# Converting the next expert's weights behind a tile's own work, and choosing layer two's first expert early

**Trace summary.** The page is one execution under the profiler, slowest core; times in us unless marked ns, Lnnn a source line. Parts: engine busy times, 40 slices in busy tenths (PEclk is TensorE's granted clock), DMA queues, the critical chain, the costliest instruction groups (busy, mean ns, idle before and its releaser), DMA issues.

```text
span 1057.6 us, 18804 instructions
## 1 busy us (share of the span) xinstructions
PE 968.1 (92%) x5357; PEld 819.4 (77%) x5358; DVE 611.5 (58%) x1595; ACT 395.6 (37%) x722; POOL 173.4 (16%) x259
## 2 busy tenths in 40 slices
PE   4999999999478999999999998628999999999995
PEld 3999999998467888888888886527888888888883
DVE  6766666566569787896987968675222225222221
ACT  3655555554253334433352524125222225222220
POOL 1282000000022111111111111012211122112110
PEclk9999999999579999999999998858999999999997
DMA  9898664520235243351551315035111113111110
GB/s 152 209 272 172 131 142 98 120 59 31 96 125 194 79 160 118 127 201 40 200 188 58 119 40 189 30 98 169 53 50 40 40 42 118 40 40 43 46 40 8
DMA packets 138519, 110.41 MB, mean 104 GB/s; under 512 B 101887, under 2 KB 114223, under 8 KB 138352
## 3 DMA queue, kind: packets, MB, share of 16 engines
q1 hardware_dynamic: 127440, 74.51, 26.4%
q0 software_dynamic: 11040, 35.42, 10.2%
HBM read 87.36 MB, written 23.33 MB: 105 GB/s over the span
## 4 chain that ended last, share of the span: by engine, by line
PE 85%; DVE 6%; issue 3%; DMA 2%; ACT 1%; SPq 1%; DVEq 1%; POOL 0%; ACTq 0%; POOLq 0%
PE PS L1118 28%; PE PS L1098 27%; PE PS L325 8%; PE PS L303 7%; PE PS L1106 4%; PE PS L313 4%; PE PS L268 2%; PE PS L1087 2%; PE PS L289 2%; DMA stage<-in_moe_w_dram 1%; PE PS L280 1%; DVE val L870 1%; DVE W L1223 0%; ACT W L1188 0%; DMA k_rows<-in_k_dram 0%
## 5 line engine op out<-in xcount | busy, mean ns | idle before, releaser
L1118 PE MATMUL PS<-W,hT_high 128*128 (+1 forms) x880 | 285.6, 406 | 11.1 <-DVE hT_low L1283 11.1
L1098 PE MATMUL PS<-W,xT_high 128*128 (+1 forms) x880 | 279.6, 399 | 8.4 <-DVE xT_low L1214 8.3
L1118 PEld LDWEIGHTS PS<-W,hT_high 128*128 128x128 f32 x880 | 164.2, 192 | 48.2 <-issue 8.5
L1098 PEld LDWEIGHTS PS<-W,xT_high 128*128 128x128 f32 x880 | 163.1, 190 | 41.0 <-DVE xT_low L1214 5.3
L1118 PE MATMUL PS<-W,hT_low 128*128 (+1 forms) x440 | 176.1, 400 | 0.0
L1098 PE MATMUL PS<-W,xT_low 128*128 (+1 forms) x440 | 173.5, 394 | 0.0
L1234 DVE CUSTOM_DVE_ANT_0 products<-y,gate_columns 128x512 f32<-128x512 f32 x236 | 148.6, 686 | 0.0
L1200 ACT ACTIVATE hT_high<-PS 128x512 fp32r<-128x512 f32 x110 | 59.7, 595 | 216.9 <-PE PS L1106 216.9
L1194 ACT ACTIVATE h<-PS 128x512 f32<-128x512 f32 x110 | 64.5, 596 | 199.6 <-PE PS L1098 199.6
L1214 DVE TENSOR_TENSOR xT_low<-PS,xT_high 128x512 fp32r<-128x512 f32 x57 | 39.3, 690 | 160.0 <-ACT xT_high L1180 156.5
L538 ACT ACTIVATE pbuf<-biased_scores,nmax 128x256 f32<-128x256 f32 (+1 forms) x192 | 87.3, 488 | 106.8 <-DVE nmax L425 105.4
(11 more groups left out here) (224 smaller groups left out, 1057.6 us busy)
## 6 DMA issues: line engine op xcount, KB each, us to landing
stage<-in_moe_w_dram SPq DMA_DIRECT2D x80, 512.0 KB, 5.1
mixed<-y POOLq DMA_DIRECT2D x30, 256.0 KB
q_rows<-in_q_dram SPq DMA_DIRECT2D x32, 192.0 KB, 3.8
k_rows<-in_k_dram SPq DMA_DIRECT2D x32, 192.0 KB, 4.2
v_rows<-in_v_dram SPq DMA_DIRECT2D x32, 192.0 KB
attended<-x_rows SPq DMA_DIRECT2D x16, 384.0 KB, 3.3
v_before<-in_v_dram SPq DMA_DIRECT2D x32, 150.0 KB
stage<-in_moe_w_dram POOLq DMA_DIRECT2D x8, 512.0 KB, 8.8
```

The source lines that it names most:

```text
L1098: last = pe.matmul(t.PS[:, f, :], lhs[:, c, :], t.W[:, bass.ds(w + part, 512)], start=c == 0 and n == 0, stop=c == KD - 1 and n == 2)
L1118: last = pe.matmul(t.PS[:, 2, :], lhs[:, c, :], t.W[:, bass.ds(off + (c * D + part), D)], start=c == 0 and n == 0, stop=c == KF - 1 and n ...
```

**Old kernel.**

| | before |
|---|---|
| median of three runs | 1060.11 us |
| the profiled execution | 1059.44 us, span 1057.6 us |
| TensorE matmuls busy | 968.1 us (92%) |
| VectorE busy | 611.5 us (58%) |
| ScalarE busy | 395.6 us (37%) |
| mean granted TensorE clock | 0.956 |
| share of the chain that ended last | PE 85%, DVE 6%, issue 3%, DMA 2%, ACT 1% |

**Task.**

```python
def _moe2_ref(x, modality_id, w_gate, modality_bias, w1, w2):   # layer 1; layer 0 is the same without the bias
    N, D = x.shape                                              # 3072, 512; F = 1024, E = 8
    logits = x @ w_gate + modality_bias[modality_id]
    e_idx = np.argmax(logits, axis=1)
    ...
    gate_w = probs[np.arange(N), e_idx]
    out = np.zeros((N, D), dtype=np.float32)
    for e in range(E):
        mask = e_idx == e
        if not mask.any():
            continue
        h = np.maximum(x[mask] @ w1[e], 0.0)
        out[mask] = gate_w[mask, None] * (h @ w2[e])
    return out

def reference(**kwargs):
    attn_out = _attn_ref(**attn_kwargs)          # B, H, S, D = 4, 8, 768, 64
    x = np.ascontiguousarray(attn_out.transpose(0, 2, 1, 3)).reshape(B * S, H * D)
    x = _moe_ref(x=x, **moe_kwargs)
    return _moe2_ref(x=x, **moe2_kwargs)
```

**Change tried.** Chunks 0 to 3 of the next set are converted at the end of an expert's first tile, behind the split of its hidden rows, and chunks 4 to 7 after the expert's last tile. `first_choice` runs at the start of layer 0 and in the first tile of every expert of layer 0 but the last; the load of layer 1's first set waits for the last of these choices, and its chunks 4 to 7 are converted at the start of layer 1. There, two of the five products by which the value table is filled (`other_values`) come after the first tile's input split. VectorE reads the first expert's bounds before it takes the values, and the first expert stands outside of the loop. In layer 1's routing the matmul on `star` follows the counting matmuls.

```diff
@@ routing
+    ahead_of_rows = 6 if layer else groups
...
-        for g in range(3, groups):
+        for g in range(3, ahead_of_rows):
+            dve.tensor_tensor(group(g), group(2), slots(vals[g]), ALU.mult).then_inc(st.valued, 1)
+
+    def other_values(dve):
+        for g in range(ahead_of_rows, groups):
             dve.tensor_tensor(group(g), group(2), slots(vals[g]), ALU.mult).then_inc(st.valued, 1)
@@ mixture
-            j = j + eng.value_load(t.na_i[0:1, 0:1], min_val=1, max_val=E)
+            j = eng.value_load(t.na_i[0:1, 0:1], min_val=1, max_val=E) + j
+        elif isinstance(j, int):
+            return (j % 2) * 2 * WBUF, (j + 1) % 2 * 2 * WBUF
@@ experts
-    def experts(eng, tile):
-        def one(j, split):
-            first, end = span(eng, j)
+    def experts(eng, tile, late_weights, ahead=None):
+        def one(j, m, bounds):
+            first, end = bounds
             _, other = halves(eng, j)
-            tile(first, j, other, split)
+            tile(first, j, other, m)
             more = eng.snap(end - first)
             with eng.If(more > 1):
                 with eng.Fori(first + 1, end) as i:
                     tile(i, j, other, None)
+            if m is st:
+                late_weights(j, other)
         n = active(eng)
+        bounds = span(eng, 0)
+        if ahead is not None:
+            ahead()
         with eng.If(n > 1):
-            with eng.Fori(0, n - 1) as j:
-                one(j, st)
-        one(eng.snap(n - 1), after)
+            one(0, st, bounds)
+            with eng.If(n > 2):
+                with eng.Fori(1, n - 1) as j:
+                    one(j, st, span(eng, j))
+        j = eng.snap(n - 1)
+        one(j, after, span(eng, j))
@@ sync
-            sp.wait_ge(s.star_known, 3)
+            sp.wait_ge(s.star_known, 3 * n)
+            hold(sp, s.passed_sp)
@@ scalar, tile
             x_high(i + 1)
-            if m is not None:
-                w_high(m, j, other, range(0, KD))
             for f in range(2):
                 act.wait_ge(st.h_turned, 2 * i + f + 1)
                 act.activation(t.hTh[...], t.PS[:, 3 + f, :], ACT.Copy).then_inc(st.h_high, 1)
             if m is not None:
-                w_high(m, j, other, range(KD, NCH))
+                w_high(m, j, other, range(0, KD))
+
+        def late_weights(j, other):
+            w_high(st, j, other, range(KD, NCH))
+        if layer:
+            late_weights(-1, halves(act, 0)[0])
         x_high(0)
@@ vector, tile
             x_low(i + 1)
-            if m is not None and m is not st:
-                first_choice()
             weigh_y(i, range(E // 2, E))
             move_logits(i)
-            if m is not None:
-                w_low(m, j, other, range(0, KD))
             gate_y(i)
             ...                                   # the split of the hidden rows
             weigh_y(i + 1, range(0, E // 2))
+            if layer == 0 and m is st:
+                first_choice(j + 1)
             if m is not None:
-                w_low(m, j, other, range(KD, NCH))
+                w_low(m, j, other, range(0, KD))
+
+        def late_weights(j, other):
+            w_low(st, j, other, range(KD, NCH))
+
+        def ahead():
+            take_values(dve)
+            ...
         x_low(0)
-        take_values(dve)
-        ...
-        experts(dve, tile)
+        if layer:
+            other_values(dve)
+            late_weights(-1, halves(dve, 0)[0])
+        else:
+            first_choice(0)
+        experts(dve, tile, late_weights, ahead)
```

More of the change, by code:

```diff
@@ L753, in routing @@
     group = lambda g: val[:, 0:nt, g, :]
+    vals = {3: t.col_b[:, 5 if layer else 2, 0:nt], 4: t.gate3[:, 0, 0:nt], 5: t.gate3[:, 1, 0:nt],
+            6: t.gate3[:, 2, 0:nt], 7: t.col_b[:, 6, 0:nt]}
+    ahead_of_rows = 6 if layer else groups
     within, total = t.PS[:, 0, 0:nt * E], t.PS[:, 1, 1:1 + nt * E]
@@ L803, in find_rows @@
         else:
+            dve.wait_ge(st.counted, 2)
             link(dve, dve.tensor_tensor(t.te[:, 0, :], t.te[:, 0, :], star, ALU.max))
@@ L866, in find_rows @@
             dve.wait_ge(s.modality_chain, 3)
-        vals = {3: t.col_b[:, 5 if layer else 2, 0:nt], 4: t.gate3[:, 0, 0:nt], 5: t.gate3[:, 1, 0:nt],
-                6: t.gate3[:, 2, 0:nt], 7: t.col_b[:, 6, 0:nt]}
-        for g in range(3, groups):
+        for g in range(3, ahead_of_rows):
+            dve.tensor_tensor(group(g), group(2), slots(vals[g]), ALU.mult).then_inc(st.valued, 1)
+    def other_values(dve):
+        for g in range(ahead_of_rows, groups):
             dve.tensor_tensor(group(g), group(2), slots(vals[g]), ALU.mult).then_inc(st.valued, 1)
@@ L908, in count_and_rows @@
     def count_and_rows(pe):
[L909 to L912, removed]
         pe.wait_ge(st.chosen, 1)
@@ L915, in count_and_rows @@
         pe.matmul(total, t.ones[:, :], chosen.rearrange("p (i e) -> p e i", e=E), start=True, stop=True).then_inc(st.counted, 1)
+        if layer:
+            pe.matmul(t.PS[:, 2, 2 * MAXT:2 * MAXT + 2 * E], t.ones[:, :],
+                      t.star[:, :, :].rearrange("p a e -> p (a e)"), start=True, stop=True).then_inc(st.counted, 1)
         pe.wait_ge(st.placed, 1)
@@ L933, in sum_values @@
         last.then_inc(st.tabled, 1)
-    return find_rows, take_values, exps_and_rows, count_and_rows, sum_values
+    return find_rows, other_values, take_values, exps_and_rows, count_and_rows, sum_values
 DQ = NQ * D // E
@@ L956, in spread_gate2, with mixture @@
     act.wait_ge(s.wg2_spread, 2)
-def mixture(t, s, layer, w1, w2, next_w1, next_w2, src, dst, take_values, sum_values):
+def mixture(t, s, layer, w1, w2, next_w1, next_w2, src, dst, other_values, take_values, sum_values):
     st = s.moe[layer]
@@ L1202, in tile @@
             if m is not None:
-                w_high(m, j, other, range(KD, NCH))
+                w_high(m, j, other, range(0, KD))
[3 more added lines that the diff above has]
+            late_weights(-1, halves(act, 0)[0])
         x_high(0)
-        experts(act, tile)
+        experts(act, tile, late_weights)
     def vector(dve):
@@ L1251, in move_logits, with first_choice @@
                .then_inc(st.logits_moved, 1)
-        def first_choice():
+        def first_choice(k):
             now = t.logits2[:, 2, :]
+            if not isinstance(k, int) or k:
+                dve.wait_ge(s.star_known, 3 * k)
             best, rank, picked = t.star_f[:, 0:1], t.star_f[:, 1:2], t.star_f[:, 3:3 + E]
             dve.reduce_max(best, now, AX.X).then_inc(s.star_chain, 1)
-            dve.wait_ge(s.star_chain, 1)
+            dve.wait_ge(s.star_chain, 4 * k + 1)
             dve.scalar_tensor_tensor(picked, now, best, t.rank_e[:, :], ALU.is_ge, ALU.mult)\
                .then_inc(s.star_chain, 1)
-            dve.wait_ge(s.star_chain, 2)
+            dve.wait_ge(s.star_chain, 4 * k + 2)
             dve.reduce_max(t.star_f[:, 2:3], picked, AX.X).then_inc(s.star_chain, 1)
-            dve.wait_ge(s.star_chain, 3)
+            dve.wait_ge(s.star_chain, 4 * k + 3)
             dve.tensor_scalar(rank, t.star_f[:, 2:3], 1.0, None, ALU.max).then_inc(s.star_chain, 1)
-            dve.wait_ge(s.star_chain, 4)
+            dve.wait_ge(s.star_chain, 4 * k + 4)
             dve.tensor_scalar(t.star_i[:, :], rank, -1.0, float(E), ALU.mult, ALU.add).then_inc(s.star_known, 1)
@@ L1286, in tile @@
             weigh_y(i + 1, range(0, E // 2))
+            if layer == 0 and m is st:
+                first_choice(j + 1)
             if m is not None:
-                w_low(m, j, other, range(KD, NCH))
-        x_low(0)
-        take_values(dve)
[L1291 to L1296, removed]
-        experts(dve, tile)
+                w_low(m, j, other, range(0, KD))
[3 more added lines that the diff above has]
+            take_values(dve)
+            if layer == 0:
+                dve.memset(t.lg_y[:, :], 0.0).then_inc(st.lg_part, 1)
+                dve.sem_inc(st.lg_part, 2)
+                dve.wait_ge(st.lg_part, 3)
+                dve.wait_ge(s.slot_biased, 4)
+                dve.wait_ge(s.wg2_spread, 2)
+        x_low(0)
+        if layer:
+            other_values(dve)
[3 more added lines that the diff above has]
+        experts(dve, tile, late_weights, ahead)
         tiles = dve.value_load(t.tb_i[0:1, E:E + 1], min_val=E, max_val=MAXT - 1)
@@ L1319, in stages @@
     general_loads, general_pe, general_act, general_dve = general_attention(t, s, q, k, v, x1)
-    find0, values0, exps0, count0, sum0 = routing(t, s, 0)
-    find1, values1, exps1, count1, sum1 = routing(t, s, 1)
+    find0, other0, values0, exps0, count0, sum0 = routing(t, s, 0)
+    find1, other1, values1, exps1, count1, sum1 = routing(t, s, 1)
     loads0, rows0, mix_pe0, mix_act0, mix_dve0 = \
-        mixture(t, s, 0, moe_w1, moe_w2, moe2_w1, moe2_w2, x1, x2, values0, sum0)
+        mixture(t, s, 0, moe_w1, moe_w2, moe2_w1, moe2_w2, x1, x2, other0, values0, sum0)
     loads1, rows1, mix_pe1, mix_act1, mix_dve1 = \
```

(3 more changed lines are left out.)

**After the run.** The edit saved 1.3% of the run time.

The changed kernel takes 1046.09 us (median of four runs, 1045.80 to 1046.73) against 1060.19 us: a ratio of 0.9867 with a 95% interval of 0.985 to 0.9884. The profiled execution took 1046.11 us, its span 1044.2 us against 1057.6 us, so 13.4 us are to be found in the two traces.

What follows compares the result with a forecast made beforehand. TensorE was taken to set the time in the tiles, 12.4 us each; gains of 3.3 + 1.5 + 3.5 + 2.8 + 2 + 2.5 + 2 = 17.6 us, less 2.5, left 15 us: 1045 us, range 1039 to 1052.

Steps and rivals of the forecast that it cites:

- Conversions ahead of the split hold TensorE at layer 0's start: Layer 0's start: four conversions, 4.63 us together, delay the first down product 3.30 us; moving them gains 3.3 plus 1.5 us clock.
- At layer 0's last expert a wait of 3.5 us and 2.8 us of low clock go: Layer 0's last expert: the down product's wait of about 3.5 us and 2.8 us of low clock should both go.
- a late request for the weights: Layer 0's last expert: weights are asked for only after the choice, DMA takes 5.78 us, down product starts about 3.5 us late.
- At layer 1's start 6.5 us are gained: Layer 1's start: moving two value products returns 2 us, reading bounds earlier 2.5 us, and clock perhaps 2 us.
- A backlog on VectorE takes 2.5 us at six expert switches: Layer 0's switches: late conversions fall shortly ahead of the next first tile's, with a choice between; 2.5 us taken off.
- at worst 3 us at each (about 1064 us): Strongest opposing case: backlog and register waits hold TensorE 3 us at each of six switches, clock falls; slower's chance 0.04.
- the three places named: Layer 0's start, layer 0's last expert and layer 1's start, where TensorE stands still; 17.6 us together before the deduction.

**Why the prediction was right.**

It said 1045 us (1039 to 1052) and the kernel takes 1046.09 us, against 1060.19 before. The main cause is the place of the weight conversions in the queues of ScalarE and VectorE. With one late choice as before, and all the rest of the change, the kernel took 1040.81 us, so the gain needs no early choice. Layer 1's start is the smaller part of it: 4.0 of 13.4 us between the traces, and 2.4 us between the medians with its two moves undone. With the conversions of the up weights put back ahead of the split of a first tile's hidden rows, and all else as changed, the kernel took 1063.72 us, 17.6 us more, and TensorE waited for that split 14.1 us in nine places of layer 0 instead of 1.9 us in one. The kernel before waited 9.1 us for it in three; the other 5.0 us are at expert switches where it had no such wait.

Point by point:

- *Conversions ahead of the split hold TensorE at layer 0's start; behind it they cost nothing (4.8 us expected with the clock).* 5.0 us were gained by this, since the 3.30 us wait and the slow stretch behind it went; but behind the split the conversions were not quite free: the next tile's input split came late by 1.00 us, which leaves 4.0 us.
- *At layer 0's last expert a wait of 3.5 us and 2.8 us of low clock go.* 7.0 us were gained; the wait in the trace was 3.89 us. The prediction laid this wait to a late request for the weights as well as to the order. The order alone removes it: with the choice made late again and the conversions behind the split, TensorE did not wait there. In the changed kernel the early choice brought nothing, for the load cannot start before the previous set's last conversion frees the slots. That ended at 630.6 us (four from 625.99, 4.63 us), the first load went out at 630.79, and with the late choice it went out at 632.11. Whether an early choice alone would have helped the kernel before is open. There the slots had been free from 600.2 us on and the load waited for the choice until 634.8, so the prediction's late request was real; and the run with the early choice kept and the up weights ahead of the split (a wait of 4.15 us) does not settle it, because its slots came free only at 640.8 us.
- *At layer 1's start 6.5 us are gained.* Moving two value products away and reading the bounds earlier was to shorten two waits, and the clock was to rise. This term was too large: layer 1's start gave 4.0 us. The waits shrank from 3.84 to 2.58 us and from 3.93 to 2.09 us, of which the prediction had counted on 2 and 2.5 us, and the clock still fell, so that the second up product took 7.35 us instead of 8.09, where 2 us of clock had been hoped for. About 1 us of the gain is not from these moves at all: TensorE waited 4.76 us instead of 5.76 for the gathered rows, and with the two moves undone that wait was still 4.77 us. What shortened it is open. With the two moves undone TensorE waited 4.83 and 3.31 us for the two input splits, and the kernel took 1048.51 us.
- *A backlog on VectorE takes 2.5 us at six expert switches, or at worst 3 us at each (about 1064 us).* It took none there: from layer 0's third tile to its last, every tile of the changed kernel took 12.4 us on average (26 tiles in 322.50 us), switches included. It took 1.0 us in one place that the prediction did not name, layer 0's first tile, where the first choice of 1.3 us stands ahead of four conversions of 4.63 us together.
- *Not in the sum at all:* layer 0's last down product took 7.41 us instead of 5.86, at a lower clock after a wait of 1.94 us that both kernels have. This cost 1.5 us.

So one term was 2.5 us too large and a cost of 1.5 us was missed, against a deduction that was 1.5 us too large and gains in layer 0 that were 0.9 us better. Most of it cancelled, so that a total within 1.1 us of the forecast is in part luck; that the gain lies at the three places named, and that conversions behind the split cost little, is not.

The two halves of the change go together. With the up weights behind the split, but the down weights converted in the same tile right after them, the kernel took 1111.29 us: ScalarE waited in order for chunks whose slots had only just come free, and the next tile's rectifier waited behind it, up to 8.12 us at a time. In the changed kernel, with the down weights at the expert's end, ScalarE waited 1.0 us in all of layer 0 for chunks to land.

And the early choice, the part of the change that adds work, is a loss. With the choice made once, late, the kernel took 1040.81 us; with it left out of layer 0's first tile alone 1041.56 us, against 1046.86 us for the unaltered kernel beside it. Only 1.0 us of that is the wait which the choice causes. Most of the rest, 4.7 us in the traces, is TensorE's clock in three short stretches. Each stands right after a wait that is there with the choice and without it: 1.94 us in both at the last down product of either layer, and 2.08 against 1.71 us at layer 1's second up product. How the first tile's choice bears on that clock stays open. The 1.0 us wait at 324 us is not enough by itself: in the trace with layer 1's value products and bounds put back as before the change, that wait was there as well, and both last down products ran at full clock.

**What to carry to other kernels.**

An in-order engine that serves both a tile and a prefetch should do the tile's own work first, and convert the prefetched data only once they have landed (1046.09 us here, against 1063.72 and 1111.29 us with either rule broken); a wait for a transfer that stands ahead of the tile's next step is passed on to the engines that need that step. Before making a decision earlier so that a load can start earlier, look at what else the load waits for: in the kernel before it was the decision alone, but once the conversions had moved it was a free slot, and the earlier decision bought nothing. Small work added to an engine that is 59% busy was free in most tiles, but in the first one, where conversions and the tile's own splits stand close together, a chain of 1.3 us cost a wait of 1.0 us.

**What the runs showed of the hardware.**

TensorE's clock after a short wait is not settled by the length of the wait. The last down product of layer 0 stands behind a wait of 1.94 us in every trace, and its 24 matmuls took 5.86 us in the kernel before, 7.41 us in both traces of the changed kernel and in the one with the up weights ahead, and 5.87 or 5.88 us with the late choice, with no choice in the first tile, with layer 1's start undone, and with the down weights in the first tile. Where it went slow, the clock did not always fall with the wait, but could fall after TensorE had begun to work again. In the first trace of the changed kernel the product was slow from its start at 661.21 us (granted clock 0.54 until 664.6 us and 0.96 after it); in the second it began at full clock at 661.77 us and slowed within its first few matmuls, with no wait between:

```profile
661.77 0.72 PE L1135 MATMUL PS<-W,hT_high 128*128 x2 [1.94 <-DVE hT_low L1301]
662.33 0.51 PE L1135 MATMUL PS<-W,hT_low 128*128 x1
662.63 1.05 PE L1135 MATMUL PS<-W,hT_high 128*128 x2
```

The granted clock of this second trace was 0.50 from 662.6 to 665.9 us, the lower of the two levels (1.2 GHz instead of 2.4 GHz), and 1.00 after that. In the trace with the up weights ahead it was 1.00 for the first 0.9 us of the product and 0.52 from 678.0 to 681.5 us. The page "TensorE: Matmul & The Clock Gate" of the Trainium skill says, in "What's actually happening", that the window in which activity is watched is free-running and does not start anew with the kernel, and that the point at which the clock changes varies from run to run for that reason. That the same wait is followed by either clock, and that the fall comes at different points of the product, agrees with this. But the outcome was far steadier than that: the mean granted clock was 0.961 or 0.962 in all eight runs of the changed kernel, on two occasions, and 0.964 or 0.965 in all four with the late choice; only without the choice in the first tile was it mixed (0.965 in three runs, 0.963 and 0.962 in the two slowest). What fixes it is open. For whoever compares kernels at the level of 0.5%, a difference in steps of 1.5 us can be clock and not work, and repeating the runs of one kernel need not average it away; the waits in the trace are the surer measure.
